# Two MoE layers on one core: tile pairs as 2x2 block products in seven multiplications

**Trace summary.** How to read it: one execution, slowest core, us unless ns; L and a number is a source line. 1 busy time by engine, 2 the same in 40 slices (tenths; PEclk the granted TensorE clock), 3 DMA queues, 4 the chain that set the end, 5 groups by cost and what they waited for, 6 DMA issues and landing times.

```text
span 1894.7 us, 22915 instructions
## 1 busy us (share of the span) xinstructions
PE 1869.3 (99%) x8962; PEld 1528.8 (81%) x8962; DVE 689.6 (36%) x1294; ACT 516.2 (27%) x738; POOL 180.7 (10%) x109
## 2 busy tenths in 40 slices
PE   7999999999999999999999999999999999999999
PEld 5788888888888888888888888888888888888887
DVE  6654445444544454445132313231322222222211
ACT  4223232322323232322333222222222222222211
POOL 6600000000000000000344010101010101010000
PEclk8999999999999999999999999999999999999999
DMA  8111111111111110110322010101010101010000
GB/s 286 31 28 51 34 52 28 51 34 38 45 26 56 28 57 23 56 28 19 110 100 78 1 45 1 46 1 45 1 46 0 45 1 45 1 45 0 23 1 23
DMA packets 56413, 77.09 MB, mean 41 GB/s; under 512 B 40176, under 2 KB 40176, under 8 KB 52976
## 3 DMA queue, kind: packets, MB, share of 16 engines
q1 hardware_dynamic: 53856, 57.69, 9.9%
q10 hardware_dynamic: 2448, 17.83, 2.3%
HBM read 56.63 MB, written 18.87 MB: 40 GB/s over the span
## 4 chain that ended last, share of the span: by engine, by line
PE 97%; DVE 1%; issue 0%; ACT 0%; SPq 0%; DMA 0%; DVEq 0%
PE out_ps L479 32%; PE gate_ps L470 31%; PE val_ps L470 31%; PE att_ps L454 2%; PE att_ps L432 2%; DMA first<-k_in 0%; DVE row_sum L547 0%; DVE shared L578 0%; SPq L229 0%; PE out_ps L454 0%; DVE h_lo L612 0%; SPq L245 0%; PE att_ps L462 0%; PE att_ps L463 0%; PE out_ps L432 0%
## 5 line engine op out<-in xcount | busy, mean ns | idle before, releaser
L610 DVE TENSOR_TENSOR act_h<-val_ps,act_h 128x512 f32<-128x512 f32 x216 | 149.3, 691 | 1002.2 <-PE val_ps L470 1002.1
L479 PE MATMUL out_ps<-h_hi,w_hi 128*128 128x512 f32 x864 | 343.4, 397 | 0.0
L470 PE MATMUL gate_ps<-x_hi,w_hi 128*128 128x512 f32 x864 | 337.4, 390 | 4.6 <-issue 3.0
L479 PE MATMUL out_ps<-h_lo,w_hi 128*128 128x512 f32 x864 | 337.5, 391 | 0.0
L479 PE MATMUL out_ps<-h_hi,w_lo 128*128 128x512 f32 x864 | 336.8, 390 | 0.0
L470 PE MATMUL gate_ps<-x_lo,w_hi 128*128 128x512 f32 x864 | 336.2, 389 | 0.0
L470 PE MATMUL gate_ps<-x_hi,w_lo 128*128 128x512 f32 x864 | 336.1, 389 | 0.0
L470 PE MATMUL val_ps<-x_hi,w_hi 128*128 128x512 f32 x864 | 336.1, 389 | 0.0
L470 PE MATMUL val_ps<-x_lo,w_hi 128*128 128x512 f32 x864 | 336.1, 389 | 0.0
L470 PE MATMUL val_ps<-x_hi,w_lo 128*128 128x512 f32 x864 | 336.1, 389 | 0.0
L375 ACT ACTIVATE h_hi<-act_h 128x512 fp32r<-128x512 f32 x216 | 136.5, 632 | 618.9 <-DVE act_h L610 618.9
(11 more groups left out here) (67 smaller groups left out, 1002.4 us busy)
## 6 DMA issues: line engine op xcount, KB each, us to landing
w_raw<-w_in SPq DMA_DIRECT2D x24, 768.0 KB, 5.1
mid<-out_stage ACTq DMA_DIRECT2D x9, 1024.0 KB, 3.9
shared<-mid SPq DMA_DIRECT2D x9, 1024.0 KB, 4.8
shared<-q_in SPq DMA_DIRECT2D x33, 256.0 KB, 2.6
shared<-k_in SPq DMA_DIRECT2D x66, 128.0 KB, 2.8
shared<-v_in SPq DMA_DIRECT2D x33, 256.0 KB, 2.6
out<-out_stage ACTq DMA_DIRECT2D x8, 1024.0 KB, 3.9
out<-out_stage SPq DMA_DIRECT2D x4, 256.0 KB, 2.8
```

The lines of the kernel that those rows point to most:

```text
L470: mm = pe.matmul(to, w_parts[wp][:, f, j, k * P:(k + 1) * P], x_parts[xp][half][:, k, :], start=(k == 0 and i == 0), stop=(k == KC - 1 and ...
L479: mm = pe.matmul(out_ps[:, dc, :], w_parts[wp][:, f, 2, dc * P:(dc + 1) * P], h_parts[hp][:, f % 2, :], start=(f == 0 and i == 0), stop=(f ...
L610: dve.tensor_tensor(act_h[:, :], val_ps[:, :], act_h[:, :], ALU.mult).then_inc(h_done, 1)
```

**Timings so far.**

| | before |
|---|---|
| median of 3 runs | 1894.82 us |
| span of the profiled execution | 1894.7 us |
| TensorE (PE) busy | 1869.3 us, 99% |
| VectorE (DVE) busy | 689.6 us, 36% |
| ScalarE (ACT) busy | 516.2 us, 27% |
| GpSimd (POOL) busy | 180.7 us, 10% |
| chain that ended last | PE 97%, of it 94% the MoE's matmuls |
| DMA | 77.09 MB, mean 41 GB/s |

**Task.**

```python
scores = scale * np.matmul(q_c, k_c.transpose(0, 1, 2, 4, 3))      # chunks of 64 tokens, 8 heads of 64
scores = scores - np.max(scores, axis=-1, keepdims=True)
attn = np.exp(scores)
attn = attn / (np.sum(attn, axis=-1, keepdims=True) + 1e-09)
x = np.matmul(attn, v_c)                                           # -> (4608, 512)
def moe(x):                                                        # w_gate, w_val 512x1536, w_out 1536x512
    g = x @ w_gate
    return (g * (1.0 / (1.0 + np.exp(-g))) * (x @ w_val)) @ w_out
x = moe(x)                                                         # weights of layer 1
xn = x / np.sqrt(np.mean(x * x, axis=-1, keepdims=True) + 1e-06) * rms_g
out = moe(xn)                                                      # weights of layer 2
```

**Change tried.** Eight of the nine tiles are taken in pairs, and both MoE products of a pair are computed as products of 2x2 blocks with seven block multiplications in place of eight. The operands' sums are made on chip: those of the tokens and of the hidden blocks by GpSimd and VectorE, those of the weights once a layer, kept in DRAM with their splits, and loaded again for each later pair. The seven results are combined in PSUM and by copies and additions of ScalarE and VectorE; the output is gathered in on-chip memory. The ninth tile goes through eight of the stored blocks as before. Attention for eight units runs ahead, K comes from DRAM already on its diagonal, and the transposes of the probabilities run on TensorE. Loops are unrolled. The diff, cut to its core:

```diff
-            def up(layer, f, j, half, to):
-                wait_split(pe, layer, f)
-                for k in range(KC):
-                    for i, (wp, xp) in enumerate(PASSES):
-                        mm = pe.matmul(to, w_parts[wp][:, f, j, k * P:(k + 1) * P], x_parts[xp][half][:, k, :], ...)
-            def down(layer, n, f):
-                pe.wait_ge(h_ready, n + (f + 2))
-                for dc in range(KC):
-                    for i, (wp, hp) in enumerate(PASSES):
-                        mm = pe.matmul(out_ps[:, dc, :], w_parts[wp][:, f, 2, dc * P:(dc + 1) * P], h_parts[hp][:, f % 2, :], ...)
+STEPS = ("P1", "P5", "P6", "P2", "P7", "P3", "P4")
+W_AT = (0, 4, 5, 1, 6, 2, 7)
+BANK_OF = (0, 2, 1, 0, 1, 2, 1)
+LAG = 2
+UP_RING, DOWN_RING = 3, 2
+H_STEP = ("11", "S1", "S2", "12", "S3", "S4", "22")
         @block.sync
+            def load_up(w):
...
+                if at < FC:
+                    sp.dma_start(wu_raw[:, slot, 1, 0:4, :, :]..., wu_in[layer, f, :, :]).then_inc(wu_loaded[slot], 16)
+                else:
+                    first = UP_USES * layer + f
+                    sp.wait_ge(wu_stored[first % UP_RING], UP_KEPT[first])
+                    for places in ((slice(0, 4),) if at >= NL else (slice(0, 3), slice(4, 8))):
+                        sp.dma_start(flat(wu[:, slot, :, places, :, :].bitcast(fp32)),
+                                     wu_kept[layer, f, :, :, places, :].rearrange("p z r n -> p z (r n)"))\
+                          .then_inc(wu_loaded[slot], 16)
         @block.tensor
+            def up(layer, pair, f, i):
...
+                elif i in (2, 3):
+                    pe.wait_ge(up_seeded, n + 1)
+                elif i == 4:
+                    pe.wait_ge(u2_saved, n + 1)
+                elif i == 5:
+                    pe.wait_ge(p5_saved, n + 1)
+                else:
+                    pe.wait_ge(val2_done, n + 1)
+                for c in range(2):
+                    for z, (wp, xp) in enumerate(PASSES):
+                        mm = pe.matmul(up_ps[BANK_OF[i]][:, :], wu[:, w % UP_RING, wp, W_AT[i], c, :], (x_hi, x_lo)[xp][:, i, c, :], ...)
+            def down(d, j):
...
+                elif j in (2, 3):
+                    pe.wait_ge(dn_seeded, d + 1)
+                elif j == 4:
+                    pe.wait_ge(acc_done, 6 * d + 2)
+                elif j == 5:
+                    pe.wait_ge(acc_done, 6 * d + 1)
+                else:
+                    pe.wait_ge(acc_done, 6 * d + 4)
...
+                for z, (wp, hp) in enumerate(PASSES):
+                    mm = pe.matmul(dn_ps[BANK_OF[j]][:, :], wd[:, v % DOWN_RING, wp, W_AT[j], :], (h_hi, h_lo)[hp][:, j, :], ...)
+            for layer in range(LAYERS):
+                for pair in range(TILE_PAIRS):
+                    for f in range(FC):
+                        for i in range(7):
+                            up(layer, pair, f, i)
+                            ds = down_step(layer, FC * pair + f, i)
+                            if ds is not None:
+                                down(*ds)
...
+                            for u in unit_steps(layer, pair, f, i, 0):
+                                scores(u, att_ps[u % 2])
+                            for u in unit_steps(layer, pair, f, i, 7):
+                                transposes(u, att_ps[u % 2])
+                            for u in unit_steps(layer, pair, f, i, 10):
+                                weighted(u, att_ps[u % 2])
         @block.vector
+            def val2(n):
+                dve.tensor_tensor(h_buf(n, 1), up_ps[1][:, :], h_buf(n, 1), ALU.add).then_inc(val2_done, 1)
+            def val1(n):
+                dve.tensor_tensor(h_buf(n, 0), up_ps[2][:, :], h_buf(n, 0), ALU.add).then_inc(val1_done, 1)
+            def gather(d, j):
...
+                if first and j in (1, 2, 3, 6):
...
+                    dve.tensor_copy(to, dn_ps[of][:, :]).then_inc(acc_done, 1)
+                else:
...
+                    dve.tensor_tensor(to, dn_ps[of][:, :], to, ALU.add).then_inc(acc_done, 1)
         @block.scalar
+            def seed_up(n):
+                act.activation(up_ps[1][:, :], up_ps[0][:, :], ACT.Copy).then_inc(up_seeded, 1)
+            def save_p5(n):
+                act.activation(h_buf(n, 1), up_ps[2][:, :], ACT.Copy).then_inc(p5_saved, 1)
+            def save_u2(n):
+                act.activation(h_buf(n, 0), up_ps[1][:, :], ACT.Copy).then_inc(u2_saved, 1)
+            def silu(n, t):
+                act.activation(gate[:, t, :], up_ps[t][:, :], ACT.Silu).then_inc(silu_done, 1)
+            def split_h_hi(g, name):
+                act.activation(h_hi[:, j, :], of, ACT.Copy).then_inc(h_hi_done, 1)
+            def seed_down(d):
+                act.activation(dn_ps[1][:, :], dn_ps[0][:, :], ACT.Copy).then_inc(dn_seeded, 1)
         @block.gpsimd
+            def product(n, t):
+                pool.tensor_tensor(h_buf(n, t), gate[:, t, :], h_buf(n, t), ALU.mult).then_inc(h_pool, 1)
...
+            def x_sum(q, nth):
...
+                    pool.tensor_tensor(xt[0], t(1, 0), t(1, 1), ALU.add).then_inc(x_sums, 1)
...
```

More of the change, by code:

```diff
@@ L32 @@
 ALL_UNITS = TOKENS // P
[L33 to L48, removed]
@@ new lines @@
+DOWN_USES = NL + FC // 2
+FIRST_UNITS = 2 * UNITS
+UNIT_AT = (1, 2, 3, 5, 6, 7, 8, 9)
+ODD_UNIT_AT = (1, 3, 5, 7)
+NORM_AT = (1, 6)
+X_ORDER = {q: tuple(range(7)) for q in range(LAYERS * TILE_PAIRS)}
+X_ORDER[0] = (0, 3, 1, 2, 4, 6, 5)
+X_ORDER[TILE_PAIRS] = (1, 2, 4, 6, 5, 0, 3)
+X_LO_DVE = (0, 1, 2, 5)
+X_LO_POOL = (3, 4, 6)
+H_HI = {"11": 1, "12": 2, "S1": 3, "S2": 4, "S4": 5, "S3": 6, "22": 7}
+H_LO_DVE = {"S1": 1, "S2": 2, "12": 3, "S4": 4, "22": 5}
+H_LO_POOL = {"11": 1, "S3": 2}
+H_STEP = ("11", "S1", "S2", "12", "S3", "S4", "22")
@@ new lines, in up_kind, with down_kind, counts @@
+def up_kind(w):
+    at = w % UP_USES
+    return "raw" if at < FC else "pair" if at < NL else "odd"
+def down_kind(v):
+    at = v % DOWN_USES
+    return "raw" if at < FC else "pair" if at < NL else "odd"
+def counts(uses, ring, kind, per):
+    at, out = [0] * ring, []
+    for use in range(uses):
+        at[use % ring] += per.get(kind(use), 0)
+        out.append(at[use % ring])
+    return out
+UP_IN = counts(LAYERS * UP_USES, UP_RING, up_kind, {"raw": 16, "pair": 32, "odd": 16})
+UP_KEPT = counts(LAYERS * UP_USES, UP_RING, up_kind, {"raw": 16})
@@ new lines, with set_of, before_in_set, x_hi_count @@
+DOWN_IN = counts(LAYERS * DOWN_USES, DOWN_RING, down_kind, {"raw": 16, "pair": 32, "odd": 32})
+DOWN_KEPT = counts(LAYERS * DOWN_USES, DOWN_RING, down_kind, {"raw": 16})
+def set_of(u):
+    return u % 4 if u < FIRST_UNITS else u % 2
+SETS = [set_of(u) for u in range(ALL_UNITS)]
+NTH = [SETS[:u + 1].count(SETS[u]) for u in range(ALL_UNITS)]
+def before_in_set(u):
+    same = [v for v in range(u) if SETS[v] == SETS[u]]
+    return same[-1] if same else None
+def x_hi_count(q, j):
+    layer, pair = divmod(q, TILE_PAIRS)
+    return layer * 30 + 7 * pair + X_ORDER[q].index(j) + 1
@@ new lines, in x_hi_odd, with x_lo_dve_base, x_lo_dve_count, x_lo_pool_count @@
+def x_hi_odd(layer, nth):
+    return layer * 30 + 28 + nth + 1
+def x_lo_dve_base(q):
+    layer, pair = divmod(q, TILE_PAIRS)
+    return layer * 18 + 4 * pair
+def x_lo_dve_count(q, j):
+    return x_lo_dve_base(q) + [k for k in X_ORDER[q] if k in X_LO_DVE].index(j) + 1
+def x_lo_pool_count(q, j):
+    return 3 * q + [k for k in X_ORDER[q] if k in X_LO_POOL].index(j) + 1
+def x_lo_odd(layer, nth):
+    return layer * 18 + 16 + nth + 1
+def build(nc, q_in, k_in, v_in, wu_in, wd_in, rms_g_in, out):
@@ L84, in build @@
[L84 to L89, removed]
+        x_hi = sb("x_hi", [P, 7, 2, TILE], fp32r)
+        x_lo = sb("x_lo", [P, 7, 2, TILE], fp32r)
+        xraw = sb("xraw", [P, 2, KC, TILE])
+        with nc.sbuf_tensor("wu_raw", [P, UP_RING, 2, 8, 2, P], fp32) as wu_raw:
+            pass
+        wu = sb("wu", [P, UP_RING, 2, 8, 2, P], fp32r)
@@ new lines, in build @@
+        with nc.sbuf_tensor("wd_raw", [P, DOWN_RING, 2, 8, P], fp32) as wd_raw:
+            pass
+        wd = sb("wd", [P, DOWN_RING, 2, 8, P], fp32r)
+        with nc.sbuf_tensor("early_sets", [P, 2, 3072], fp32) as early_sets:
+            pass
+        h_hi = sb("h_hi", [P, 7, TILE], fp32r)
+        with nc.sbuf_tensor("h_sum", [P, 7, TILE], fp32) as h_sum:
+            pass
+        h_lo = sb("h_lo", [P, 7, TILE], fp32r)
+        h_even = sb("h_even", [P, 2, 2, TILE])
+        h_odd = sb("h_odd", [P, 2, TILE])
@@ L91, in build @@
+        gate = sb("gate", [P, 2, TILE])
+        acc = sb("acc", [P, 2, KC, TILE])
+        qv0 = sb("qv0", [P, 1024])
+        with nc.sbuf_tensor("squares", [P, 2, TILE], fp32) as squares:
+            pass
+        k0 = sb("k0", [P, HEADS * P])
         with nc.sbuf_tensor("sq_parts", [P, 2, TILE], fp32r) as sq_parts:
             pass
-        out_stage = sb("out_stage", [P, KC, TILE])
-        shared = sb("shared", [P, 6, 512])
```

(269 more changed lines are left out.)

1182 lines of the change are left out of this document (826 added, 356 removed).

**Effect.**

| | before | after |
|---|---|---|
| median | 1895.6 us | 1914.16 us |
| span of the profiled execution | 1894.7 us | 1913.0 us |
| TensorE busy | 1869.3 us, 99% | 1741.7 us, 91% |
| VectorE busy | 689.6 us | 1205.2 us |
| ScalarE busy | 516.2 us | 873.5 us |

A forecast was written before the change was run, and what follows sets the result against it. The prediction took TensorE's matmuls to bound the kernel: 1,895 − 196 (fewer matmuls) + 6 (attention) + 25 (start) + 35 (waits) = 1,765 us, range 1,715 to 1,850.

The forecast's parts named there:

- 196 less for the matmuls: MoE layers: seven block products instead of eight, 6,912 matmuls in all, 864 fewer at 0.227 us, taking 196 us off.
- 6 more for attention: Attention between the matmuls: 28 units instead of 32, but transposes move to TensorE at 0.5 us a unit; +6 us.
- 25 for the start: Kernel start: eight attention units instead of four, and operand sums before the first products; +25 us until TensorE streams.
- 35 for waits: 25 us where PSUM banks are seeded, saved and reused with little cover in each layer's first pair, 10 us elsewhere.
- The strongest way to slower: In-order queues miss short handovers: 2.5 us in each of 96 blocks, 240 us, ending near 1,970 us; slower 0.08.
- the term for the other engines: Per 14.3 us hidden block: ScalarE 5.9 us, VectorE 8.3 us, neither bounding; ScalarE near 13 us in first pairs with attention.
- The stream: Weights loaded again, 2.75 MB a block at about 190 GB/s; 358 GB/s was moved before, so it fits.

**Why the prediction was wrong.**

The forecast was 1,765 us, and 1914.2 were measured. Its sum was the 1,895 us of the kernel before, 196 less for the matmuls, 6 more for attention, 25 for the start and 35 for waits.

**The matmuls were right.** 864 fewer at an unchanged 0.227 us are the forecast 196 us; the steady blocks of the kernel after last 14.28 us plus attention, as forecast. The strongest way to slower, in-order queues that miss a hand-over in every block, did not happen in every block; its mechanism came in the first pairs. Attention, forecast at +6 us, cost +5.

**The start was too small.** Forecast were +25 us until TensorE streams; the first MoE matmul came at 68.4 us instead of 32.8, so +36, and the first hidden block of layer 1 then took 27.4 us for 42 matmuls (9.5 us); 13.6 us of it TensorE waited for VectorE's low parts of the token sums. The eight units of attention run one behind the other. Three of their transposes, in TensorE's timeline after:

```profile
19.34 1.11 PE L512 MATMUL att<-ident,qv 128*128 128x128 f32 x4 [3.28 <-DVE qv L724]
...
27.30 1.11 PE L512 MATMUL up_a<-ident,early_sets 128*128 128x128 f32 x4 [3.28 <-DVE early_sets L724]
...
34.71 1.11 PE L512 MATMUL up_b<-ident,early_sets 128*128 128x128 f32 x4 [3.28 <-DVE early_sets L724]
```

Each waits for its division on VectorE, 6 to 9 us after the one before. That is read from the traces; no run changed it.

**The step that failed is the term for the other engines: "neither bounds it", and 35 us of waits.** It weighed ScalarE's and VectorE's busy time against the 14.3 us of matmuls in a hidden block and had no term for GpSimd at all. In the first pair of layer 2 GpSimd alone was busy 189 us, beside 163 us of MoE matmuls. The matmuls' stretch holds 199 us beyond its work, against 25 before: 174 us where 35 were forecast. The main cause of the outcome is work that the seven products put on GpSimd and VectorE at the beginning of each layer, in queues that run in program order: sums and low parts of the weights, together with the squares of the normalisation, which GpSimd made in the kernel before as well, stand in front of the products and low parts that TensorE waits for. With all work of these two engines on the weights left out the kernel took 1840.8 us instead of 1914.2, and with six of the seven instructions for a tile's squares left out as well 1817.8. These 96 us are about half of the saving that the matmuls gave; the kernel that leaves all this out takes 4% less time than the kernel before.

**It is the order and not only the load.** The later pairs of layer 2 show this best. There GpSimd is busy 47% of the time, and the seven instructions for a tile's squares stand in its queue in front of its share of a hidden block and wait for the tile's load. With six of the seven left out these three pairs took 6.0, 5.0 and 3.4 us less; with all seven kept and the reloads of the weights left out, so that the tile landed in 4.8 us instead of 9.0, they took 6.3, 5.0 and 3.4 us less. In the first pairs the case is less clear. With the weights' sums alone left out GpSimd was busy 58% of layer 2's first pair (128 of 220 us), and the kernel gained 13 us; but at the squares GpSimd then waited 12.9 us for the load of the tile, against 3.1, and TensorE 17.1 us for the low part behind them, against 14.5. With VectorE's subtractions on the weights alone left out the kernel gained 17 us, without GpSimd's sums and low parts 60, without both engines' work 73. So GpSimd's queue carries most of it, and the two engines' parts come near to adding up. How GpSimd's 60 us divide into its sums, its low parts and their order is not shown: the low parts were not left out alone, and no run moved an instruction to another place in a queue.

**The two engines stretch each other.** In the first pair of layer 2, VectorE and GpSimd subtract at the same moment (timeline after):

```profile
1094.49 0.68 DVE L794 TENSOR_TENSOR h_lo<-h_odd,h_hi 128x512 fp32r<-128x512 f32 x1
1094.51 1.82 POOL L1339 TENSOR_TENSOR h_lo<-h_sum,h_hi 128x512 fp32r<-128x512 f32 x1 [2.96 <-ACT h_hi L1079]
...
1095.09 1.78 DVE L794 TENSOR_TENSOR h_lo<-h_sum,h_hi 128x512 fp32r<-128x512 f32 x1
```

VectorE's first subtraction, which began 0.02 us before GpSimd's, took 0.68 us; GpSimd's took 1.82, where undisturbed ones take about 1.3, and VectorE's next 1.78. Of all 240 such subtractions of VectorE in the trace, the 108 with no GpSimd work beside them took 0.68 us on average, the 43 with GpSimd busy for at least nine tenths of their time 1.20. Additions with one input in PSUM took 0.69 us either way. The Trainium skill's page "SBUF — State Buffer", section "Who interferes with whom", says that an instruction of VectorE with two inputs in SBUF contends with a GpSimd instruction that reads SBUF, and that one with at most one such input, outside the two-port modes, does not; the trace agrees. The forecast priced every operation of VectorE at 691 ns, read from an instruction with one input in PSUM while GpSimd was idle; for the subtractions that was too low here.

**The stream was judged rightly, with one miss.** The forecast let the reloaded weights cost nothing. With the reloads left out, the three pairs of layer 1 that use them changed by no more than 0.1 us each; the traffic in them fell from 215 to 55 GB/s, and VectorE was busy 388.5 us instead of 388.6, ScalarE 305.0 instead of 305.3. The same page of the Trainium skill says that DMA does not contend with a compute engine, and this agrees. But the 13 us that the kernel gained came in layer 2: the tiles to be normalised landed in 4.8 us instead of 9.0, so GpSimd's squares waited less in front of the hidden blocks.

**What stays open.** With the work on the weights and the squares left out, some 100 us of waits remain against 25 before, and the start. The traces put 17 us of it on the first hidden block and about 4 us on the first block of each of the six later pairs, where token splits stand in the way; the rest is not taken apart, and none of it was tried.

**What to carry to other kernels.**

Fewer multiplications are paid for in additions, and these land on engines that looked idle. Price them on every engine that gets some, GpSimd too, with durations from a moment when its neighbour works, and go through each queue in program order: what stands in front of the instruction that the matmuls wait for? Busy share told little here: it fell from 83% to 58% of a stretch that became 4% shorter. What follows, but was not run, is to put work that is needed only later (here squares, 8 us at a stretch, and one-time weight preparation) behind the short steps, or on an engine without such steps.

**What was not expected of the hardware.**

Waits cost twice. After a wait of some microseconds TensorE ran at its lower clock level, 1.2 in place of 2.4 GHz, as this window of the kernel after shows (length, PE busy, granted clock, DMA share, GB/s):

```profile
1147.00:1151.00 4.00, 3.45 (x8) 0.50 0.78 328
```

In the MoE stretch 131 matmuls came at 0.36 to 0.5 us instead of 0.227, 123 of them at the lower level: 26 us of the 199. Before, there were 5. The lower level was granted for 126 us of the span, before for 18.

On GpSimd a product of one operand with itself took 1.04 us for 128x512, and a sum of two different ones 1.29 (kernel before, 18 instructions each with VectorE idle).
